# Attention with top-32 selection: the candidates of a row from seven chunks instead of eight

## The chip, the core and the metric

The kernel runs on one core of a Trainium2 chip. The metric is the time of one execution on the device in microseconds (us); lower is better. Before the change it is 1089.71 us, the median of three runs.

## What is computed

The reference is an attention that keeps only the 32 best scores of each row, followed by a routed feed-forward layer and a second one with a normalisation:

```python
scores = scale * np.matmul(q, k.transpose(0, 1, 3, 2))          # (4, 8, 576, 576)
kth = np.partition(scores, -32, axis=-1)[..., -32:-31]
mask = scores >= kth
scores = np.where(mask, scores, -1000000000.0)
attn = softmax(scores)                                          # then attn @ v
...
out[mask] = gate_w[mask, None] * (relu(x[mask] @ w1[e]) @ w2[e])  # expert e = argmax of the logits
...
return (layernorm(solu(x @ w_in)) * g_ln) @ w_out
```

There are 32 heads of 576 queries and 576 keys with 64 channels, 8 experts and 2304 tokens, all in float32. The mask must be the exact one.

## The kernel before, in words

The program has stages one behind the other. `attend_quick` is the attention. `check_quick` finds out whether its selection was exact in every row, and `attend_again` repeats the attention in a slower, always exact way if it was not. `stage_b` routes the tokens to experts, and `stage_c` runs both feed-forward layers.

`attend_quick` works on 144 tiles of 128 score rows (`TILES`): 16 pairs of heads with 9 tiles each. A tile's row has 576 scores. The selection of a tile `t` goes through four engines:

- TensorE multiplies q and k (`scores`, L535). ScalarE copies the scores from PSUM to SBUF (`save_scores`, L374), where `score` holds six tiles in turn.
- VectorE takes the eight largest of each of eight chunks of 72 scores (`candidates`, L459). That makes 64 candidates a row, `cand`, with two buffers in turn.
- VectorE then runs the chain on these 64 candidates: eight largest (L464), strike them out (L470), next eight (L478), strike out (L488), next eight (L493). The 24th candidate, scaled, becomes the `edge` (L498).
- ScalarE compares all 576 scores with the edge (`take_sides`, L382). It writes a sign for each score and the sum of the signs, `balance`, which tells how many scores of the row lie above the edge. GpSimd multiplies scores and signs (`rest`, L322), so that the scores at or below the edge can be ranked. VectorE takes the eight largest of the 576 (L475).
- The pick (L481) compares `balance` with nine allowed counts and so selects the 32nd score of the row as threshold `thr`. This needs the 24th candidate to be among the 32 best scores of its row. If a chunk held too many of the best scores for that, no count agrees, `thr` becomes 0, and `check_quick` sets `again`.
- ScalarE has computed the exponentials meanwhile (`exp`, L393, after L388 has negated the largest score). VectorE sets to zero what lies under the threshold (L503). TensorE transposes the result (`turn`, L547), ScalarE copies it (L399), TensorE multiplies it with v (`values`, L564), and ScalarE saves the result (L409; on every ninth tile two copies, L411 and L412).

The order on VectorE is written out by hand in `step`. One call of `step(t)` does the last part (`rest`) for tile t, the chain for tile t + 2 and the candidates for tile t + 3, woven into one another. Where an instruction of the chain needs the result of the one before it, a wait on a semaphore stands ahead of it, and between the two stand candidate instructions that don't depend on either. The steps run from t = -3 to 143; candidates are taken in the steps up to t = 140, the chain runs up to t = 141.

SyncE issues all loads, two pairs of heads ahead at most, and the stores of finished rows. GpSimd also splits the weights `w_in` and `w_out` into two parts, one piece a tile (`prepare`), behind a wait for that tile's pick.

Behind attention, lines L1371 and L1377 of `stage_c` bring the gathered rows `x_in` to their softmax sums. A row has 146 words for two heads: a sum, eight logits, then 64 words of each head from word 9 on, eight logits and a sum. L1377 multiplies runs of 64 words that begin at words 9, 73, 155, 219 and so on.

Of the kernel before, what the change touches and what calls it, by code (L numbers as in the profile page):

```python
# [22 lines left out]
B, H, S, DH = 4, 8, 576, 64  # L23
# [23 lines left out]
SB = 6  # L47
# [11 lines left out]
ROWS_OUT = (1 + 3 * PAIRS) * 16  # L59
UNITS = [(2 * c, 2 * c + 1) for c in range(FULL)] + [(2 * FULL,)]  # L60
RANKED_TOGETHER = (2, 2, 2, 3)
CHUNKS = 8
CW = S // CHUNKS
CAND = 8 * CHUNKS
SURE = TOPK - 8
BANK = 512
# [18 lines left out]
def wait_all(eng, *counts):  # L85

    for sem, n in counts:
        eng.wait_ge(sem, n)
# [116 lines left out]
def attend_quick(nc, q_t, k_t, v, v_g, bank, ident, x_all, g):  # L205
# [6 lines left out]
    with ExitStack() as ctx:  # L212
        def sem(name):
            return ctx.enter_context(nc.semaphore(name))

        def sb(name, shape, dt=F32):
            return ctx.enter_context(nc.sbuf_tensor(name, shape, dt))
# [5 lines left out]
        score = sb("score", [P, SB, S])  # L223
        cand = sb("cand", [P, 2, CAND])
# [19 lines left out]
        cand_done = sem("cand_done")  # L244
# [204 lines left out]
        @block.vector  # L449
        def _(dve):  # L450
            def step(t, s, rest, chain, chunks):

                c, sc = t + 2, (s + 2) % WRAP
                a, sa = t + 3, (s + 3) % WRAP
                jc, buf = sc % SB, cand[:, sc % 2, :]

                def candidates(*chunks):
                    for n in chunks:
                        ins = dve.max(cand[:, sa % 2, 8 * n:8 * n + 8], score[:, sa % SB, n * CW:(n + 1) * CW])  # L459
                    return ins  # L460

                if chain:
                    wait_all(dve, (cand_done, c + 1))
                    dve.max(top[:, jc, 0:8], buf).then_inc(max_found, 1)  # L464
                if chunks:
                    wait_all(dve, (saved, a + 1))
                    candidates(0)
                if chain:
                    wait_all(dve, (max_found, c + 1))
                    dve.match_replace(buf, top[:, jc, 0:8], buf, NEG).then_inc(left_two, 1)  # L470
                if chunks:
                    candidates(1, 2)
                if rest:
                    wait_all(dve, (rested, t + 1))
                    dve.max(top[:, s % SB, SURE:TOPK], rests[:, s % 2, :]).then_inc(rest_found, 1)  # L475
                if chain:
                    wait_all(dve, (left_two, c + 1))
                    dve.max(top[:, jc, 8:16], buf).then_inc(second_found, 1)  # L478
                if rest:
                    wait_all(dve, (rest_found, t + 1), (sided, t + 1))  # L480
                    dve.scalar_tensor_tensor(out=pick[:, :], in0=g["counts"][:, :], scalar=balance[:, s % PB:s % PB + 1],  # L481
                                             in1=top[:, s % SB, SURE - 1:TOPK], op0=ALU.is_equal, op1=ALU.mult,
                                             accum_out=g["thr"][:, t:t + 1]).then_inc(picked, 1)
                if chunks:
                    candidates(3)
                if chain:
                    wait_all(dve, (second_found, c + 1))
                    dve.match_replace(buf, top[:, jc, 8:16], buf, NEG).then_inc(left_three, 1)  # L488
                if chunks:
                    candidates(4, 5)  # L490
                if chain:
                    wait_all(dve, (left_three, c + 1))
                    dve.max(top[:, jc, 16:SURE], buf).then_inc(sure_found, 1)  # L493
                if chunks:
                    candidates(6)
                if chain:
                    wait_all(dve, (sure_found, c + 1))
                    dve.tensor_scalar(g["edge"][:, c:c + 1], top[:, jc, SURE - 1:SURE], EDGE, None, ALU.mult).then_inc(edge_ready, 1)  # L498
                if chunks:
                    candidates(7).then_inc(cand_done, 1)  # L500
                if rest:
                    wait_all(dve, (picked, t + 1), (exped, t + 1))
                    dve.scalar_tensor_tensor(out=prob[:, s % PB, 0:S], in0=score[:, s % SB, :], scalar=g["thr"][:, t:t + 1],  # L503
                                             in1=prob[:, s % PB, 0:S], op0=ALU.is_ge, op1=ALU.mult).then_inc(kept, 1)

            dve.wait_ge(g["route_loaded"], 32)
            dve.tensor_copy(mod_f[:, :], g["mod_sb"][:, :, 0]).then_inc(mod_step, 1)
            dve.wait_ge(mod_step, 1)
            mod_e = mod_f[:, :].unsqueeze(2).to_broadcast([P, TOK_T, E])
            for m, dst in enumerate((g["mod_b"], mod_other)):  # L510
                dve.scalar_tensor_tensor(out=dst[:, :, :], in0=mod_e, scalar=float(m),
                                         in1=g["bias_sb"][:, m, :].unsqueeze(1).to_broadcast([P, TOK_T, E]),
                                         op0=ALU.is_equal, op1=ALU.mult).then_inc(mod_step, 1)
            dve.wait_ge(mod_step, 3)
            dve.tensor_tensor(g["mod_b"][:, :, :], g["mod_b"][:, :, :], mod_other[:, :, :], ALU.add).then_inc(mod_step, 1)
            dve.wait_ge(mod_step, 4)
            dve.wait_ge(const_set, g["N_CONST"])
            for t in range(-3, TILES):
                step(t, t % WRAP, rest=t >= 0, chain=0 <= t + 2 < TILES, chunks=t + 3 < TILES)
            dve.wait_ge(kept, TILES)  # L520
# [1106 lines left out]
```

## Time and profile before

| | |
|---|---|
| median of 3 runs | 1089.71 us (1088.38 to 1090.59) |
| the profiled execution's own time | 1090.29 us |
| its span in the profile | 1088.4 us |
| mean granted TensorE clock in it | 0.966 |
| TensorE matmuls, busy | 925.1 us, 85% of the span |
| VectorE, busy | 753.2 us, 69% |
| ScalarE, busy | 562.3 us, 52% |
| GpSimd, busy | 349.6 us, 32% |

In the rows below PE is TensorE, PEld its weight loads, DVE VectorE, ACT ScalarE and POOL GpSimd. A row of the timeline begins with the start in us from the span's start and the duration in us; "x2" stands for two instructions merged into one row. A row of instruction groups gives line, engine, operation, output and input with their shapes, and behind the bar the busy time of the group in us, the mean duration of one instruction in ns, and the engine's idle time ahead of them. Idle time of an engine that doesn't set the pace costs nothing.

### The profile page before, as it was taken

The page shows a single profiled execution, that of the slowest core. Times are in us where ns is not written, and L with a number is a line of the kernel's source. Part 1 is how long each engine was busy: PE and PEld are TensorE (multiplying, and loading weights), DVE is VectorE, ACT ScalarE, POOL GpSimd, SP SyncE. Part 2 cuts the span into 40 slices and gives each one's busy share as a digit, 9 for nine tenths or more (in the row PEclk, how much of TensorE's full clock was granted, in tenths as well). Part 3 has the DMA queues.
Part 4 walks back from the last instruction along what each step waited for, and adds up shares of the span by engine and source line. Part 5 has one row for each costly group of instructions (what it writes and reads, how often), then busy time and mean ns, then how long its engine had stood idle before and what let it go on. Part 6 is the DMA issues. An engine that isn't in the chain of part 4 may idle for free. (4 is left out here: it accounts for less than half of the span.)

```text
span 1088.4 us, 20957 instructions
## 1 busy us (share of the span) xinstructions
PE 925.1 (85%) x6065; PEld 793.5 (73%) x6065; DVE 753.2 (69%) x3411; ACT 562.3 (52%) x1305; POOL 349.6 (32%) x380
## 2 busy tenths in 40 slices
PE   5888888888888888887148999999999999999985
PEld 3766666667666666676138988889898988889874
DVE  6999999999999999997543435253544435252532
ACT  5888888888888888886012212122112213221211
POOL 4444455554446655663020111111111111541101
PEclk9999999999999999999558999999999999999997
DMA  3024222111422221100122000101000002200000
GB/s 106 25 60 136 60 60 60 37 44 40 136 61 60 60 60 37 44 5 14 31 89 95 23 20 24 38 13 32 10 32 19 22 19 99 96 28 28 10 10 8
DMA packets 45963, 50.37 MB, mean 46 GB/s; under 512 B 24369, under 2 KB 32561, under 8 KB 45874
## 3 DMA queue, kind: packets, MB, share of 16 engines
q1 hardware_dynamic: 42514, 38.06, 12.0%
q0 software_dynamic: 3360, 11.30, 3.1%
q8 instruction: 34, 0.56, 0.2%
q14 instruction: 55, 0.45, 0.1%
HBM read 76.99 MB, written 10.63 MB: 81 GB/s over the span
## 5 line engine op out<-in xcount | busy, mean ns | idle before, releaser
L322 POOL TENSOR_TENSOR rests<-score,side 128x576 f32<-128x576 f32 x144 | 203.7, 1415 | 231.3 <-ACT side L382 231.3
L564 PE MATMUL bank<-v_sb,prob_t 128*128 128x146 f32 (+1 forms) x1440 | 232.5, 298 | 0.0
L459 DVE MAX8 cand<-score 128x8 f32<-128x72 f32 x1152 | 227.9, 223 | 0.0
L564 PEld LDWEIGHTS bank<-v_sb,prob_t 128*128 128x128 f32 (+1 forms) x1440 | 195.3, 190 | 21.6 <-issue 0.3
L547 PE MATMUL bank<-ident,prob 128*128 128x128 f32 x720 | 114.2, 286 | 84.6 <-DVE prob L503 83.4
L547 PEld LDWEIGHTS bank<-ident,prob 128*128 128x128 f32 x720 | 78.5, 143 | 134.7 <-DVE prob L503 134.1
L382 ACT ACTIVATE side<-score,bounds 128x576 f32<-128x576 f32 x144 | 112.0, 777 | 40.1 <-DVE bounds L498 39.9
L503 DVE SCALAR_TENSOR_TENSOR prob<-score,bounds,prob 128x576 f32<-128x576 f32 x144 | 115.3, 801 | 0.1
L535 PE MATMUL bank<-k_sb,q_sb 64*128 64x288 f32 (+1 forms) x576 | 112.1, 434 | 3.0 <-ACT score L374 3.0
L393 ACT ACTIVATE prob<-score,neg_max 128x576 f32<-128x576 f32 x144 | 109.6, 761 | 0.3 <-ACT neg_max L388 0.2
L475 DVE MAX8 top<-rests 128x8 f32<-128x576 f32 x144 | 107.0, 743 | 0.7 <-POOL rests L322 0.7
L399 ACT ACTIVATE prob_t<-bank 128x640 f32<-128x640 f32 x144 | 101.0, 701 | 5.1 <-PE bank L547 5.1
L1500 PE MATMUL bank<-h_t_hi,w_hi 128*128 128x256 f32 x320 | 90.5, 283 | 5.0 <-DVE w_lo L1473 5.0
L1309 ACT ACTIVATE e<-bank,stat 128x1024 f32<-128x1024 f32 x20 | 24.1, 1206 | 136.2 <-DVE stat L1404 136.2
L1500 PE MATMUL bank<-x_t_hi,w_hi 128*128 128x256 f32 x320 | 91.4, 286 | 3.6 <-DVE x_t_lo L1365 3.6
L374 ACT ACTIVATE score<-bank 128x576 f32<-128x576 f32 x144 | 91.9, 640 | 4.7 <-PE bank L535 4.3
L1500 PE MATMUL bank<-x_t_lo,w_hi 128*128 128x256 f32 x320 | 90.5, 283 | 0.0
L1500 PE MATMUL bank<-x_t_hi,w_lo 128*128 128x256 f32 x320 | 90.5, 283 | 0.0
L1500 PE MATMUL bank<-h_t_lo,w_hi 128*128 128x256 f32 x320 | 90.2, 282 | 0.0
L1500 PE MATMUL bank<-h_t_hi,w_lo 128*128 128x256 f32 x320 | 90.2, 282 | 0.0
L535 PEld LDWEIGHTS bank<-k_sb,q_sb 64*128 64x128 f32 (+1 forms) x576 | 71.6, 194 | 10.1 <-issue 5.0
L1500 PE MATMUL bank<-wout_hi,ln_t_hi 128*128 128x512 f32 x160 | 65.7, 411 | 11.9 <-DVE ln_t_lo L1436 11.9
(177 smaller groups left out, 1839.5 us busy)
## 6 DMA issues: line engine op xcount, KB each, us to landing
raw<-w SPq DMA_DIRECT2D x22, 2048.0 KB
vg_sb<-v_g SPq DMA_DIRECT2D x16, 328.0 KB, 3.7
q_sb<-q_t SPq DMA_DIRECT2D x16, 320.0 KB, 3.1
x_rows<-x_all SPq DMA_DIRECT2D x16, 292.0 KB
k_sb<-k_t SPq DMA_DIRECT2D x16, 288.0 KB, 3.8
v_sb<-v SPq DMA_DIRECT2D x32, 128.0 KB, 2.3
raw<-w_in SPq DMA_DIRECT2D x1, 2048.0 KB, 9.0
raw<-w_out SPq DMA_DIRECT2D x1, 2048.0 KB, 9.3
```

The lines of the kernel that those rows point to most:

```text
L322: pool.tensor_tensor(rests[:, s % 2, :], score[:, s % SB, :], side[:, s % 2, :], ALU.mult).then_inc(rested, 1)
L374: act.activation(score[:, s % SB, :].rearrange("p (b s) -> p b s", b=2), score_ps[s % 2][:, :, 0:HALF], ACT.Copy).then_inc(saved, 1)
L382: act.activation(side[:, s % 2, :], score[:, s % SB, :], ACT.Sign, bias=g["edge"][:, t:t + 1], scale=-EDGE_SCALE, accum_out=balance[:, s % ...
L393: act.activation(prob[:, s % PB, 0:S], score[:, s % SB, :], ACT.Exp, bias=neg_max[:, s % SB:s % SB + 1], scale=SCALE).then_inc(exped, 1)
L399: act.activation(prob_t[:, s % 2, :, :].rearrange("p c q -> p (c q)"), turned_ps[:, 0:QW], ACT.Copy).then_inc(turned_sb, 1)
L459: ins = dve.max(cand[:, sa % 2, 8 * n:8 * n + 8], score[:, sa % SB, n * CW:(n + 1) * CW])
L475: dve.max(top[:, s % SB, SURE:TOPK], rests[:, s % 2, :]).then_inc(rest_found, 1)
L503: dve.scalar_tensor_tensor(out=prob[:, s % PB, 0:S], in0=score[:, s % SB, :], scalar=g["thr"][:, t:t + 1], in1=prob[:, s % PB, 0:S], op0=A ...
L535: ins = pe.matmul(score_ps[s % 2][:, half, 0:HALF], q_sb[par][rows, c * P:(c + 1) * P], k_sb[par][rows, half * HALF:(half + 1) * HALF], st ...
L547: ins = pe.transpose(turned_ps[:, c * P:(c + 1) * P], prob[:, s % PB, c * P:(c + 1) * P], ident[:, :])
L564: ins = pe.matmul(out_ps[s % 2], prob_t[0:k, s % 2, c, :], v_sb[s // NT][0:k, c, :], start=(c == 0), stop=(c == KC - 1))
L1500: ins = pe.matmul(dst, lhs[a][:, c, l_at], rhs[b][:, c, r_at], start=(c == 0 and n == 0), stop=(c == chunks - 1 and n == len(parts) - 1))
```

## The change

Seven chunks take the place of eight. They are cut at words 0, 82, 164, 246, 329, 411, 493 and 576, so they have 82 or 83 scores. The row has 56 candidates, and the chain runs on these 56. One call of `candidates` between the second strike-out (L488) and the third `max` (L493) goes; the later ones move up in number. The semaphores and their counts stay.

```diff
-CHUNKS = 8
-CW = S // CHUNKS
+CHUNKS = 7
+CUTS = [n * S // CHUNKS for n in range(CHUNKS + 1)]
 CAND = 8 * CHUNKS
...
                     for n in chunks:
-                        ins = dve.max(cand[:, sa % 2, 8 * n:8 * n + 8], score[:, sa % SB, n * CW:(n + 1) * CW])
+                        ins = dve.max(cand[:, sa % 2, 8 * n:8 * n + 8], score[:, sa % SB, CUTS[n]:CUTS[n + 1]])
...
                     dve.match_replace(buf, top[:, jc, 8:16], buf, NEG).then_inc(left_three, 1)
                 if chunks:
-                    candidates(4, 5)
+                    candidates(4)
                 if chain:
                     wait_all(dve, (left_three, c + 1))
                     dve.max(top[:, jc, 16:SURE], buf).then_inc(sure_found, 1)
                 if chunks:
-                    candidates(6)
+                    candidates(5)
...
                 if chunks:
-                    candidates(7).then_inc(cand_done, 1)
+                    candidates(6).then_inc(cand_done, 1)
```

## Rows read from the trace of the kernel before

**Rows 1.** The page's 40 slices: busy tenths of VectorE and TensorE

```profile
PE   5888888888888888887148999999999999999985
...
DVE  6999999999999999997543435253544435252532
```

**Rows 2.** Stretches: PE, PEld, DVE, ACT, POOL busy us (count), PE clock, DMA share, GB/s

```profile
20.00:503.00 483.00, 404.53 (x2792) 330.61 (x2792) 483.00 (x2796) 425.00 (x1022) 248.90 (x220) 1.00 0.20 56
...
560.00:600.00 40.00, 26.66 (x189) 26.08 (x190) 18.02 (x25) 9.01 (x15) 4.33 (x4) 0.77 0.23 79
```

**Rows 3.** Waits from 20 to 503 us: total us, times, longest us

```profile
POOL rests L322 <- ACT side L382: 218.6, 140, 2.1
...
PE bank L547 <- DVE prob L503: 81.1, 121, 4.9
ACT side L382 <- DVE bounds L498: 38.5, 107, 2.5
```

**Rows 4.** Timeline of VectorE, one step in attention: start us, duration us

```profile
249.35 0.74 DVE L475 MAX8 top<-rests 128x8 f32<-128x576 f32 x1
250.00 0.21 DVE L478 MAX8 top<-cand 128x8 f32<-128x64 f32 x1
250.13 0.23 DVE L481 SCALAR_TENSOR_TENSOR pick<-counts,balance,top 128x9 f32<-128x9 f32 x1
...
250.28 0.23 DVE L459 MAX8 cand<-score 128x8 f32<-128x72 f32 x1
250.43 0.08 DVE L488 MATCH_VALUE_LOAD cand<-top,cand 128x8 f32 x1
250.49 0.21 DVE L488 MATCH_REPLACE8 cand<-top,cand 128x64 f32<-128x64 f32 x1
250.61 0.36 DVE L459 MAX8 cand<-score 128x8 f32<-128x72 f32 x2
250.89 0.21 DVE L493 MAX8 top<-cand 128x8 f32<-128x64 f32 x1
251.02 0.22 DVE L459 MAX8 cand<-score 128x8 f32<-128x72 f32 x1
251.15 0.14 DVE L498 TENSOR_SCALAR bounds<-top 128x1 f32<-128x1 f32 x1
...
252.07 0.22 DVE L464 MAX8 top<-cand 128x8 f32<-128x64 f32 x1
...
255.52 0.22 DVE L464 MAX8 top<-cand 128x8 f32<-128x64 f32 x1
```

**Rows 5.** Groups of instructions, each shape apart, 200 to 400 us, VectorE's `max`

```profile
L459 DVE MAX8 cand<-score 128x8 f32<-128x72 f32 x464 | 92.0, 223 | 0.0
...
L475 DVE MAX8 top<-rests 128x8 f32<-128x576 f32 x58 | 43.1, 743 | 0.0
...
L493 DVE MAX8 top<-cand 128x8 f32<-128x64 f32 x58 | 12.1, 209 | 0.0
```

**Rows 6.** Timeline of VectorE at its first tile: eight candidates in a row

```profile
10.65 1.18 DVE L459 MAX8 cand<-score 128x8 f32<-128x72 f32 x8
```

**Rows 7.** Timeline of VectorE in step 141, where no candidates are left

```profile
505.90 0.20 DVE L488 MATCH_REPLACE8 cand<-top,cand 128x64 f32<-128x64 f32 x1
506.14 0.23 DVE L493 MAX8 top<-cand 128x8 f32<-128x64 f32 x1
```

**Rows 8.** Waits of VectorE from 17 to 504 us

```profile
DVE top L475 <- POOL rests L322: 0.7, 1, 0.7
```

**Rows 9.** Groups of VectorE behind attention, 560 to 1089 us, each shape apart

```profile
L1377 DVE TENSOR_TENSOR x_in<-x_in,x_sum 128x512 f32<-128x512 f32 x22 | 14.2, 689 | 1.1
...
L1365 DVE TENSOR_TENSOR x_t_lo<-bank,x_t_hi 128x512 fp32r<-128x512 f32 x20 | 12.9, 685 | 1.6 <-DVE stat L1448 1.5
...
L1410 DVE TENSOR_SCALAR stat<-stat 128x1 f32<-128x1 f32 x20 | 2.9, 144 | 1.4 <-ACT e L1309 1.4
...
L1371 DVE TENSOR_SCALAR x_sum<-x_in 128x16 f32<-128x16 f32 x11 | 1.8, 166 | 7.3 <-DMA x_in<-x_rows,ids_in 7.3
```

## The prediction

> **What bounds the kernel now.** I read the page's slices first. The run has two long stages: VectorE (DVE) is full up to the middle of the run, where attention ends, and TensorE takes over behind it [rows 1]. The stretch table makes it exact: from 20 to 503 us VectorE is busy 483.00 of 483.00 us, with TensorE at its full granted clock (1.00, the 2.4 GHz level), ScalarE (ACT) at 88% and GpSimd (POOL) at 52% [rows 2]. The list of waits agrees: in that stretch TensorE waits 81.1 us for `prob` and ScalarE 38.5 us for `bounds`, both from VectorE, and GpSimd 218.6 us for ScalarE; VectorE stands there with no wait at all [rows 3]. So inside attention every nanosecond of VectorE's queue is a nanosecond of the program, as long as nobody else has to be waited for. The change touches only this queue.
>
> **How to price a VectorE instruction here.** Its duration is not its price: instructions overlap. The timeline shows that L478 starts 0.65 us after L475 although L475 lasts 0.74 us [rows 4]. What counts is the distance from start to start. Slope: `max` lasts 743 ns on 576 elements and 209 ns on 64, each standing behind another `max` [rows 5], so (743 - 209) / 512 = 1.043 ns an element. Fixed part: eight candidate `max` in a row take 1.18 us [rows 6]; less the 0.22 us of the last one, seven distances make 0.96 us, 137 ns each, of which 72 x 1.043 = 75 ns are elements. That leaves 62 ns. The pair at 250.61 gives the same: 0.28 us to the next start, 140 ns each, 65 ns over the elements; a candidate between others (251.02 to 251.15) gives 130 ns, 55 ns over [rows 4]. I take 60 ns.
>
> **The change, part by part**, for one of the 141 steps (t = 0 to 140) that run with candidates while VectorE sets the pace.
> - One candidate `max` fewer. The scores read stay 576, so only the fixed part goes: -60 ns.
> - The five chain instructions on `buf` (three `max`, two `match_replace`) run over 56 elements, not 64: 5 x 8 x 1.043 = -42 ns. `match_replace` has the same 0.12 us distance as those `max` (250.49 to 250.61) [rows 4], so I give it the same slope.
> - Waits. None is added, but each is covered by what stands in front of it. The tail shows a bare wait of VectorE on itself: L488 ends at 506.10, L493 starts at 506.14, 0.04 us later [rows 7]. The critical place is L488 to L493, where two candidates become one: `match_replace` lasts 0.20 us on 56 elements, plus 0.04 is 0.24 us; what now fills the time is its own distance of 0.12 less 0.01, and one candidate of 60 + 82 x 1.043 = 146 ns: about 0.26 us. It stays covered, by some 0.02 us; had it been bare, L493 would start late by the difference alone. The other waits keep one candidate in front, longer by 10 ns. L481, the pick, waits for L475 and has only L478 in front: L475 ends at 250.09, the pick starts at 250.13 [rows 4], which is already the bare 0.04 us. L478 gets 8 ns shorter, and up to these 8 ns may turn into a wait. Ends 0 and 8 ns; I take 1 ns lost, since the pick still follows L478 without a visible gap. Nobody else is held longer: behind the pick stand only VectorE's own instructions.
> - Start and end. On the first tile VectorE waits once, 0.7 us, for GpSimd's `rests` [rows 8], so I give the first three candidate sets nothing (if that cover is gone, 0.3 us). Step 141 has the chain alone: 0.04 us.
> - Reads that start elsewhere. The chunks now begin at words 82, 164, 246, 329, 411 and 493; the last three are odd. No row of attention shows a long read from an odd word. The nearest row is L1377 behind attention: it reads and writes runs of 64 words that start at odd words (9, 73, 155 and so on) and takes 689 ns for 512 elements, against 685 ns for L1365, whose tiles start even [rows 9]. That is 4 ns an instruction at most, and that with eight odd runs in it. Ends: 0 and 3 x 4 = 12 ns a step; I take 0, because the row's runs are shorter and more numerous than ours.
>
> Sum: 60 + 42 - 1 = 101 ns a step, x 141 = 14.2 us, nearly all of it on the path. The profiled execution took 1090.29 us (span 1088.4), so it becomes 1076.0. It stands 0.58 us above the median of the three runs, 1089.71; from the median the same sum gives **1075.5 us**.
>
> **Who is late next.** ScalarE waits 38.5 us for the edge, over some 140 steps 0.27 us a step [rows 3]; it loses 0.10 and keeps 0.17. TensorE waits 81.1 / 140 = 0.58 us a step and GpSimd 1.56 [rows 3]. All three have room, so VectorE stays the bound and the gain is not cut. Behind attention everything starts earlier by the same amount and nothing there reads `cand`. No DMA is moved or added, and SP's queue waits on the same counts.
>
> **Weighing a rule.** The runs at odd words in L1377 cost no more than even ones [rows 9]. The Trainium skill, "Vector Engine (DVE) Microarchitecture Reference", section 5.2 (Measured stream behaviour on trn2), says that a port keeps its full rate only while consecutive elements come as pairs of neighbouring words that start on an 8-byte boundary, and measured 1.30 against 1.054 ns a column for pairs from odd words. By that figure, an estimate from the page, 247 elements in the three odd chunks would cost 61 ns a step more and the result would be near 1084. By the row it is nothing. I side with the row, whose runs, like ours, are long.
>
> **The rivals.**
> 1. *Odd reads cost more, and the gain is gone.* The worst rate per element that I find is L1371, which reads single words a stride apart: 166 ns for 16 elements against 144 ns for the one of L1410, the same operation [rows 9], so 22 / 15 = 1.47 ns an element, 0.42 over the usual 1.043. On 247 elements that is 105 ns a step: with the 101 saved, 1090 us, no change. For: nothing but those single words. Against: L1377. The page's rule of the part above belongs here. Chance 5% for this and all that lies between.
> 2. *The other side: every word of a chunk with an odd start takes two slots.* Place: the candidate `max` of the last three chunks. Price: 247 x 1.043 = 258 ns, less 101 saved, +157 ns x 141 = +22 us, so 1112 us. It decides from 0.41 ns an element on, where 247 elements eat 101 ns. Against: L1377 would have needed 512 x 1.043 = 534 ns more. Chance 2%.
> 3. *The fixed part is larger.* The widest distance behind a candidate is the one before L488, 250.28 to 250.43, 150 ns, 75 over the elements [rows 4]. If the removed one was worth that, 116 ns a step and 16.4 us go, and 1073.3 is left. The same section of the Trainium skill has about 75 ns for an instruction after queue overlap, which would give the same. Against: 55 to 65 ns everywhere else in [rows 4, 6], the place of the removed one among them. Chance 7%, inside the range.
> 4. *Another engine takes part of the gain.* ScalarE has two more copies on every ninth tile; should it then be late for several steps, half the gain could stay out: 1082.5. Against: 0.17 us a step left to catch up. Chance 3%.
> 5. *The change doesn't do what it says.* Fewer chunks make it likelier that more than 8 of a row's best scores share a chunk. If the 24th candidate is below the 32nd score of its row, the pick finds no count, `again` is set, and the exact attention runs as a whole. Its seven passes over 576 elements a tile at 0.65 us [rows 4] make 4.6 us x 144 = 660 us: 1735 us. On the reference's own draw the 24th candidate is at worst 30th in its row with seven chunks, 29th with eight, so the pick still finds it. Chance 1%.
>
> **How the numbers follow.** The forecast has 82%, rival 3 another 7%. Up from 1075.5: 12 ns of odd starts (1.7 us) and the 7 ns left of the pick (1.0 us), not both in full, 2.0. Down: rival 3, 2.1. On both sides 1 us, as runs of one kernel differ: the three lie between 1088.38 and 1090.59. In the first passes behind attention the granted clock is mixed, 0.77 from 560 to 600 us [rows 2], and where it rises against the work may fall differently. That makes **1072.5 to 1078.5**. A change of under 0.2% (2.2 us, the distance of the three runs) can't be told from none. Faster by more: 82 + 7 + 3 and most of rival 1, 0.95. Same: 0.02. Slower: rivals 2 and 5, 0.03.
>
> **What would show it.** After the change VectorE should have no wait from step 0 to 140, the distance from one L464 to the next should fall from 3.45 us (252.07 to 255.52) [rows 4] to 3.35, there should be 1008 candidate `max` (1152 now) some 10 ns longer than 223, and the chain's `max` should last about 201 ns. Odd reads would show as L459 durations that fall into two groups; a lost cover as a gap before L493 or L481; ScalarE as next bound as a wait of VectorE for GpSimd at L475. ScalarE's waits for `bounds` should shrink by some 14 us. I am wrong if the step falls by under 90 or over 115 ns, or if the stages behind attention move by more than 2 us.

## The result and the profile after

The changed kernel takes 1077.65 us, the median of five runs (1077.56 to 1079.8), against 1090.17 us for the kernel before on the same chip (1088.38 to 1090.9): a ratio of 0.9888, 95% interval 0.9877 to 0.99, 12.5 us faster. The forecast was 14.2 us and 1075.5 us, with a range of 1072.5 to 1078.5. The profiled execution of the changed kernel took 1078.81 us, with a span of 1077.1 us.

The stretches of the changed kernel first (columns as in [rows 2]):

```profile
20.00:488.00 468.00, 400.67 (x2777) 327.19 (x2777) 467.88 (x2642) 420.44 (x1017) 247.14 (x219) 1.00 0.21 58
...
498.50:1077.10 578.60, 506.62 (x3203) 452.93 (x3202) 253.15 (x528) 124.29 (x253) 89.89 (x127) 0.93 0.10 35
```

VectorE is still full through attention, 467.88 of 468 us, and the clock there is still 1.00. Attention's last L503 starts at 498.53 us; it started at 510.82 us before, so 12.3 us are gained by then. What follows it lasts 578.6 us, against 577.6 in the profiled execution before. So the gain was made inside attention and kept.

The waits of the changed kernel from 17 to 490 us (total, times, longest):

```profile
PE bank L547 <- DVE prob L503: 70.7, 108, 4.8
ACT side L382 <- DVE bounds L498: 29.3, 109, 2.4
...
DVE top L475 <- POOL rests L322: 0.8, 1, 0.8
```

Against [rows 3] the others wait less for VectorE, and VectorE still has the one wait of the start. Nothing here says that anything went wrong. The groups of 200 to 400 us tell more (mean ns behind the busy time, as in [rows 5]):

```profile
L459 DVE MAX8 cand<-score 128x8 f32<-128x82 f32 x296 | 63.6, 232 | 0.0
...
L475 DVE MAX8 top<-rests 128x8 f32<-128x576 f32 x60 | 44.6, 743 | 0.0
L459 DVE MAX8 cand<-score 128x8 f32<-128x83 f32 x119 | 28.6, 240 | 0.0
L481 DVE SCALAR_TENSOR_TENSOR pick<-counts,balance,top 128x9 f32<-128x9 f32 x60 | 14.1, 235 | 0.0
...
L493 DVE MAX8 top<-cand 128x8 f32<-128x56 f32 x60 | 12.0, 201 | 0.0
```

L493 fell from 209 to 201 ns, as eight elements should have it, and L475 is as it was. But L481, the pick, which the change doesn't touch, has a mean of 235 ns; before it was 223. The timeline of one step of the changed kernel:

```profile
250.37 0.74 DVE L475 MAX8 top<-rests 128x8 f32<-128x576 f32 x1
251.02 0.20 DVE L478 MAX8 top<-cand 128x8 f32<-128x56 f32 x1
251.14 0.23 DVE L481 SCALAR_TENSOR_TENSOR pick<-counts,balance,top 128x9 f32<-128x9 f32 x1
251.29 0.08 DVE L481 DVE_READ_ACCUMULATOR pick<-counts,balance,top 128x1 f32 x1
...
251.51 0.20 DVE L488 MATCH_REPLACE8 cand<-top,cand 128x56 f32<-128x56 f32 x1
251.63 0.24 DVE L459 MAX8 cand<-score 128x8 f32<-128x82 f32 x1
251.78 0.20 DVE L493 MAX8 top<-cand 128x8 f32<-128x56 f32 x1
...
252.97 0.21 DVE L464 MAX8 top<-cand 128x8 f32<-128x56 f32 x1
...
256.33 0.21 DVE L464 MAX8 top<-cand 128x8 f32<-128x56 f32 x1
```

This step, 252.97 to 256.33, takes 3.36 us; it was 3.45 [rows 4]. L493 starts 0.27 us after L488, without a gap, so that cover held. From here on a **step** is the mean over 140 tiles, from the start of L503 for tile 0 to that for tile 140, and the **pick time** runs from the start of the pick to the start of its accumulator read (the row DVE_READ_ACCUMULATOR behind it), the mean over the tiles 1 to 140; tiles are counted from 0:

| kernel | L503 of tile 0, of tile 140 (us) | step (us) | pick time (ns) |
|---|---|---|---|
| before | 19.87, 503.54 | 3.455 | 146 |
| changed | 19.80, 491.28 | 3.368 | 159 |

The step fell by 87 ns, not by 101, and 13 of the missing 14 ns are in the pick. On 125 tiles the pick time is about 153 ns; on 15, every ninth, it is about 213. One of those, with what stood around it on ScalarE, GpSimd and VectorE (three timelines of the changed kernel):

```profile
43.28 0.30 ACT L419 ACTIVATE v_sb<-bank 128x40 f32<-128x40 f32 x2
43.45 0.79 ACT L382 ACTIVATE side<-score,bounds 128x576 f32<-128x576 f32 x1
```

```profile
44.40 1.42 POOL L322 TENSOR_TENSOR rests<-score,side 128x576 f32<-128x576 f32 x1 [2.13 <-ACT side L382]
```

```profile
45.56 0.28 DVE L481 SCALAR_TENSOR_TENSOR pick<-counts,balance,top 128x9 f32<-128x9 f32 x1
45.77 0.08 DVE L481 DVE_READ_ACCUMULATOR pick<-counts,balance,top 128x1 f32 x1
```

Every ninth tile ScalarE has two more copies (L419, the gate columns of the next pair of heads) ahead of its sign pass, which then starts some 0.21 us after the edge in place of 0.04. GpSimd's multiply, which waits for the signs, runs to 45.82, and the pick gets to its accumulator read at 45.77. No semaphore ties this pick to this multiply, which belongs to the next tile. In the kernel before the same lateness was 0.10 us and no pick was long.

### The profile page after: what moved, and what is told of

Same layout as the page of the kernel before. It is cut to its first block and busy times, and to the rows that moved or that the text cites. A ratio compares the mean times of both kernels' runs of the same rounds, so it can differ in the third digit from the quotient of the medians.

```text
span 1077.1 us, 20813 instructions
## 1 busy us (share of the span) xinstructions
PE 923.9 (86%) x6065; PEld 792.5 (74%) x6065; DVE 740.5 (69%) x3267; ACT 560.2 (52%) x1305; POOL 350.0 (32%) x380
## 5 line engine op out<-in xcount | busy, mean ns | idle before, releaser
L459 DVE MAX8 cand<-score 128x8 f32<-128x82 f32 (+1 forms) x1008 | 218.9, 234 | 0.0
L503 DVE SCALAR_TENSOR_TENSOR prob<-score,bounds,prob 128x576 f32<-128x576 f32 x144 | 115.3, 801 | 0.2
L475 DVE MAX8 top<-rests 128x8 f32<-128x576 f32 x144 | 107.0, 743 | 0.8 <-POOL rests L322 0.8
```

## The experiments

Theory A: what is missing is lost at the pick, in two ways. It waits for L475 longer, since L478, alone between the two, got shorter; and on every ninth tile it cannot run while GpSimd's multiply does. Theory B: the chunks with odd starts cost it. All steps and pick times below are made as in the table above; each ratio is against the runs of the kernel before that were made beside it.

### Even cuts

```diff
-CUTS = [n * S // CHUNKS for n in range(CHUNKS + 1)]
+CUTS = [0, 82, 164, 246, 330, 412, 494, S]
```

> Edit: the chunks are cut at 0, 82, 164, 246, 330, 412, 494 and 576, so all start at even words. Theory A (what is missing of the forecast is lost at the pick, L481, by 13 ns a step on average): nothing moves, the step stays at 3.368 us, every candidate max of 82 scores stays near 146 or 153 ns from start to start, the time stays at 1077.6 us within 1. Theory B (the odd starts of three chunks cost the missing 13 ns a step): the step falls to 3.355 us and the time to about 1075.8 us, and the candidates from odd words get shorter by 4 ns each.

Measured: 1077.86 us (ratio 0.9877, 0.9863 to 0.9891), L503 at 19.77 and 491.26, step 3.368, pick time 159. Nothing moved. In the changed kernel the fifth chunk, 82 scores from word 329, takes 153 ns from start to start, and in this one, from word 330, 153 too. The odd starts cost nothing, and theory B falls. With it goes, for reads of this length, the rule on pairs of words that the prediction weighed (the Trainium skill, "Vector Engine (DVE) Microarchitecture Reference", section 5.2): the estimate made from it was 61 ns a step, and the measurement is 0.

### The chain on 64 columns

```diff
-CAND = 8 * CHUNKS
+CAND = 8 * CHUNKS + 8
...
+            dve.memset(cand[:, :, 8 * CHUNKS:CAND], NEG).then_inc(mod_step, 1)
+            dve.wait_ge(mod_step, 5)
```

> Edit: seven chunks, but the chain runs over 64 columns again, the last eight filled with the strike-out value. This takes the chain's part of the change away. Theory A: the five chain instructions get 5 x 8.3 = 42 ns back, but L478, 8 ns longer, hides the pick's wait for L475 again (-7 ns), and the pick stands 25 ns later against GpSimd's multiply, so the long picks on every ninth tile fall from 67 ns to 43 ns over the usual (-3 ns on average): step 3.400 us, time 1082.1 us. Theory B: +42 ns, step 3.410 us, time 1083.5 us.

Measured: 1082.41 us (0.992, 0.9908 to 0.9933), L503 at 19.97 and 495.75, step 3.398, pick time 148.5. The step grew by 31 ns, not by 42: the chain takes its 42 and the pick gives 10 back. The longest pick time of a tile is 167 ns here, so the long picks went almost wholly, where I had left them 43 ns over the usual. So the chain's part of the change was worth 42 ns on paper and 31 net.

### The pick behind a candidate

```diff
+                if chunks:
+                    candidates(3)
                 if rest:
                     wait_all(dve, (rest_found, t + 1), (sided, t + 1))
                     dve.scalar_tensor_tensor(out=pick[:, :], ...
-                if chunks:
-                    candidates(3)
```

> Edit: the candidate max behind the pick moves ahead of it, nothing else. Theory A: the pick no longer waits for L475 nor for GpSimd; it goes from 159 ns (mean, start to accumulator read) to 146 on every tile, -13 ns a step; the moved candidate now stands behind a max and may cost 13 ns less too (146, not 159), if the match load behind the pick does not take that over. Step 3.342 to 3.355 us, time 1074.0 to 1075.8 us. Theory B: step 3.368 us, time 1077.6 us.

Measured: 1075.15 us (0.9851, 0.9836 to 0.9865), L503 at 19.62 and 487.74, step 3.344, pick time 136. VectorE's timeline:

```profile
252.59 0.19 DVE L478 MAX8 top<-cand 128x8 f32<-128x56 f32 x1
252.71 0.22 DVE L459 MAX8 cand<-score 128x8 f32<-128x83 f32 x1
252.85 0.20 DVE L483 SCALAR_TENSOR_TENSOR pick<-counts,balance,top 128x9 f32<-128x9 f32 x1
252.99 0.07 DVE L483 DVE_READ_ACCUMULATOR pick<-counts,balance,top 128x1 f32 x1
252.99 0.08 DVE L488 MATCH_VALUE_LOAD cand<-top,cand 128x8 f32 x1
```

The step fell by 24 ns, with the same instructions in another order. The pick gives 23 (159 to 136), the moved candidate 13 (it stands behind a `max` now, 146 in place of 159), and the match load behind the pick takes 14 back; L478 gives 1 to 2 more. The pick time went below the 146 of the kernel before: 136 is its own time, and the 10 above it were a wait already. A run of the kernel before with the same move tests that:

> Edit: the kernel before, eight chunks, with the one move of the earlier run: the candidate ahead of the pick. In the changed kernel this took the pick from 153 to 136 ns. Theory A (the pick's wait for L475 was there before the change too: 146 ns before, 10 over the bare 136, and the change lengthened it by 7): the pick goes from 146 to 136, the moved candidate from 148 to 135, the match load behind the pick gives 14 back, as it did there: step 3.446 us in place of 3.455, time 1.3 us below the kernel before. Rival (146 ns is the pick's own time with eight chunks): the pick stays at 146, step 3.455 us, time unchanged.

Measured: 1088.77 us (0.9984, 0.9974 to 0.9995), L503 at 19.91 and 502.27, step 3.445, pick time 136. So the bare wait was there before, worth 10 ns, hidden in the pick's duration, and the change lengthened it to 17: 7 of the 8 ns that L478 gave up. The traces show the same from the other side. The accumulator read starts 189 ns behind the end of L475 (median) in the kernel before and in the changed one alike, though the pick starts 43 ns behind that end in the one and 35 in the other. In every run with L478 alone between the two it is 188 ns at the least; with a candidate there as well, it is 303 or more. So it is the end of L475 that sets the time of this read, and not the start of the pick.

### ScalarE's two copies behind the sign pass

```diff
             for t in range(TILES):
                 if t + 2 < TILES:
                     take_sides(t + 2, (t + 2) % WRAP)
+                if t > 0 and (t - 1 + WEIGH_EARLY) % NT == 0 and t - 1 + WEIGH_EARLY < TILES:
+                    save_weighed((t - 1 + WEIGH_EARLY) // NT)
...
-                if (t + WEIGH_EARLY) % NT == 0 and t + WEIGH_EARLY < TILES:
-                    save_weighed((t + WEIGH_EARLY) // NT)
```

> Edit: ScalarE's two copies of the weighed gate columns (save_weighed, every ninth tile) move from ahead of take_sides to right behind it. Theory A: the sign pass of that tile no longer starts 0.2 us late, GpSimd's multiply no longer ends 255 ns into the pick two steps later, the 15 long picks (67 ns each over the usual) go, and the 7 ns a step of the pick's own wait stay: step 3.361 us, time 1076.6 us. Rival (the long picks come from something else that happens every ninth tile): they stay, step 3.368 us, time 1077.6 us.

Measured: 1076.51 us (0.9863, 0.9849 to 0.9878), L503 at 19.90 and 490.66, step 3.363, pick time 153 with none above 156 from 20 to 480 us. The long picks went, and the 7 ns on every tile stayed. The times of this run and of the changed kernel overlap; the step and the pick time decide.

### GpSimd later on every tile

```diff
...
                 pool.wait_ge(sided, t + 1)
+                pool.tensor_copy(idle[:, :], g["ident"][:, 0:64]).then_inc(idled, 1)
+                pool.wait_ge(idled, t + 1)
                 at_least(pool, rest_found, t - 1)
```

> Edit: seven chunks as changed, and GpSimd makes a small copy (64 columns, into a tile nobody reads) between the wait for ScalarE's signs and its multiply, so every multiply ends some 0.2 to 0.3 us later. No semaphore ties the pick to this multiply: it belongs to the next tile. Theory A (the pick cannot run while GpSimd's multiply does): in the changed kernel the long picks reached the accumulator read 43 ns before the multiply's profiled end; so here all 141 picks get long, the start-to-read time being the multiply's end minus 43 ns, some 250 to 330 ns in place of 153, and the step 0.1 to 0.2 us longer. Rival (the long picks belong to ScalarE's late sign pass of every ninth tile): the other tiles' picks stay at 153 ns, step near 3.37 us.

Measured: 1103.96 us in one run, L503 at 20.40 and 515.60, step 3.537, pick time 330. GpSimd's timeline, then VectorE's (this kernel's L326 is the multiply and L485 the pick):

```profile
251.22 0.24 POOL L323 COPY idle<-ident 128x64 f32<-128x64 f32 x1 [1.31 <-ACT side L386]
251.53 1.41 POOL L326 TENSOR_TENSOR rests<-score,side 128x576 f32<-128x576 f32 x1
```

```profile
252.57 0.40 DVE L485 SCALAR_TENSOR_TENSOR pick<-counts,balance,top 128x9 f32<-128x9 f32 x1
252.90 0.07 DVE L485 DVE_READ_ACCUMULATOR pick<-counts,balance,top 128x1 f32 x1
```

The multiply ends at 252.94, the accumulator read starts at 252.90, and so on 139 of the 140 tiles: from 40 to 46 ns ahead of the multiply's end. On the tiles 1 to 140 of all eleven kernels of this study, no accumulator read of the pick starts more than 48 ns ahead of that end. ScalarE's sign pass was on time here on all tiles (41 ns after the edge at most). It is GpSimd's multiply that holds the pick; ScalarE only decides when it ends. The 0.3 us by which the multiply starts later made the step 0.17 us longer.

### A dummy in the place of the removed candidate

```diff
...
                     candidates(4)
+                    dve.max(spare[:, :], score[:, sa % SB, 0:8])
```

> Edit: seven chunks as changed, plus a max over 8 scores into a tile nobody reads, in the place of the removed candidate (behind candidates(4)). It measures the fixed part of such an instruction by itself. Theory A: 60 ns fixed and 8 ns for eight elements, step 3.436 us, time 1087.2 us. Rival (75 ns fixed): step 3.451 us, time 1089.3 us.

Measured: 1086.59 us (0.9959, 0.9943 to 0.9975), L503 at 19.83 and 499.74, step 3.428. The dummy moves the next start by 68 ns, so 60 is fixed and 8 go to the eight elements, as expected. The step grew by 60 ns only, since the long picks disappear with the longer step (pick time 153) and one stray gap with them.

### Both moves, and six chunks

> Edit: the candidate ahead of the pick and save_weighed behind take_sides, both. If the pick behind a candidate waits for nothing any more, the second move has nothing left to give: step 3.343 us as with the first alone, time 1075.1 us. If there is still a stall of ScalarE's making, the step falls below 3.340 us.

Measured: 1074.93 us (0.9859, 0.9839 to 0.9878), L503 at 19.63 and 487.74, step 3.344, pick time 136: as with the first move alone. With a candidate ahead of it the pick has nothing left to wait for, so the second move finds no long pick to cure.

The last run keeps both moves and takes the change one step further:

```diff
-CHUNKS = 7
+CHUNKS = 6
...
-                    candidates(1, 2)
+                    candidates(1)
...
-                    candidates(4)
+                    candidates(3)
```

(the candidate ahead of the pick becomes the third, the later ones move up).

> Edit: as the run with both moves, but six chunks of 96, so the change is taken one step further; the 24th candidate is then at worst the 31st of its row on the reference's draw, still within the 32. Theory A: again 60 ns for one max fewer and 42 ns for a chain on 48 columns, no new wait: step 3.241 us, 14.4 us less than with both moves, 1060.7 us. Rival (ScalarE, with some 3.2 us of work and couplings a tile, becomes the bound): step 3.27 us or more, VectorE waits for GpSimd at L475 or for ScalarE at L503, time 1064 us or more.

Measured: 1061.21 us (0.9729, 0.9715 to 0.9744), L503 at 19.72 and 473.72, step 3.243, pick time 139. This step fell by 101 ns, the whole of what the arithmetic gives, 14.1 us over 140 tiles. It is the fastest kernel of the study, 29.5 us under its kernel before (1090.69 us) where seven chunks alone gave 12.5. Two steps at the very start are longer (3.35 and 3.47 us); behind them VectorE waits for nobody, so ScalarE has not become the bound. The price is in the data: with six chunks the 24th candidate reaches the 31st place of its row on the reference's draw and at the 33rd the exact attention would run again. Five chunks, where that draw goes beyond the 32nd, were not tried, and the time of the second attention was not measured.

## Why the prediction was right, and by how much not

**What bounds.** Right: VectorE's queue in attention, and it alone. All 12.3 us were gained there.

**One candidate fewer, 60 ns.** Right: the dummy measures 60 fixed in this place, behind another `max`. Rival 3, 75 ns, is out, and with it, for this instruction, the figure of about 75 ns that it cites from the Trainium skill, "Vector Engine (DVE) Microarchitecture Reference", section 5.2.

**The chain, 42 ns.** Right in itself: L493 fell by 8 ns, and 42 come back with 64 columns.

**L488 to L493.** Right: no gap.

**Odd starts, 0 ns.** Right; rivals 1 and 2 are out.

**The pick: "I take 1 ns lost".** This is the term that failed. The ends were 0 and 8 ns, and the value was 7. The argument was that the pick still follows L478 without a visible gap. There was none to see, since the wait lies inside the pick's duration: its 223 ns held 10 ns of wait before, as the pick times of 146 and 136 show. The prediction's own reading, that the pick starts at the bare 0.04 us behind L475, spoke for the end of 8 and not for 1.

**"All three have room."** Right of the engines' totals, wrong of one moment. ScalarE's lateness on every ninth tile rose from 0.10 to 0.21 us as its spare time fell, and came back to VectorE through GpSimd, without a semaphore. Rival 4 had the ninth tile and ScalarE's copies, without saying which, and a far too high price (7 us). The long picks cost 213 - 146 = 67 ns on 15 tiles, 1.0 us.

**The sum** closes: 60 + 42 = 102 ns gained a step; 13 lost at the pick (159 less 146: 7 on the usual tiles, 67 on the 15), and one stray gap of 0.2 us on tile 67, 1.4 ns a step. That leaves 88, and 87 were measured. My own mark of a wrong step, a fall by under 90 ns, is therefore met, although the time lies in the range. Of the 14.2 us forecast, 2.0 were missing inside attention. That the range took them up is partly luck: it had up to 1.7 us of room for the odd starts, which cost nothing, while the long picks (1.0 us) and the gap (0.2 us) stood at nothing. The two large terms, 60 and 42 ns, were no luck.

## What to carry to other kernels

Price an instruction of a full queue by the distance from start to start, and look for short waits inside a duration, too: an instruction with only a short one between itself and the one it waits for may contain them. Shortening what stands in front of such a wait gains nothing; putting independent work there does, here 24 ns a step for moving one line. When a queue gets shorter, look at which instructions of other engines now run beside it, and not only at the semaphores.

## What the runs showed of the hardware that was not expected

**GpSimd holds a VectorE instruction that no semaphore ties to it.** In the run with GpSimd late, the accumulator read of the pick starts 40 to 46 ns ahead of the multiply's profiled end, and in the changed kernel 41 to 48 ns on the 15 long ones. The pick reads two tiles from SBUF, `counts` and `top`, and the multiply reads two as well; the `max` instructions ahead of it, with one input, run beside the same multiply unharmed (743 ns for L475). The Trainium skill, "SBUF — State Buffer", section "Who interferes with whom", says that a VectorE instruction with two SBUF inputs contends with a GpSimd instruction that reads SBUF, that the ports the two share are an exclusive lock, and that the order of issue decides who blocks. The runs agree with that: the multiply is the first here, and the pick waits almost to its end. A pick with one SBUF input was not tried, so the port itself is argued and not shown.

**The neighbour sets some of the price.** A `max` behind another `max` starts its successor 8 ns sooner than one behind a strike-out or the edge (134 ns against 143 with 72 scores, from start to start), and behind the pick's accumulator read it takes 148.

**A stray gap** of 0.2 us ahead of L503 stands on tile 67 of the changed kernel and of the runs with even cuts, with either move, with both and with GpSimd late, on tiles 6 and 134 with the chain on 64 columns, and nowhere in the kernel before, with the dummy or with six chunks. The traces narrow it down. Count VectorE's instructions in the trace from the first, with those that only wait: at all eight gaps L503 is the 64th of a block of 128, and no other L503 that runs beside candidates, in any of the eleven kernels, stands at that place. At each of the eight, a transfer of 8 KB of the kind that the profile calls "instruction" starts 0.66 to 0.69 us behind the start of L503. That the gap comes from how the instructions are laid out and loaded is therefore likely, but no run tested it, and such transfers go by elsewhere without a gap.
